# Attention pairs taken two at a time, and lighter helpers around them

## The diff under test

- In attention the steps come in twos. An odd step makes the scores of its pair and then the transposes of pairs j-3 and j-2; an even step makes scores and then the value products of pairs j-4 and j-3. `score` and `prob` have 8 parts instead of 4.
- The rank matmuls take fp32r operands. VectorE reads the rank from PSUM, picks the chosen expert's position and weight, and converts it; GpSimd has fewer steps left before each scatter.
- The low halves of the first expert's weights are made by VectorE in 8 parts of 512 columns for each matrix.
- The first three weight loads come in quarters of 512 KB. The zero fill of `y_sorted` goes in pieces of one slot on SyncE's queue, one behind each tile's loads.
- TensorE, VectorE and ScalarE read the number of slots ahead of the first slot, and slot 1 stands outside the loop.
- The dense part has 4 output buffers.

```diff
-        out_sb = [at("out_sb0", [P, DM], F32, misc + 6 * KB), at("out_sb1", [P, DM], F32, misc + 44 * KB)]
+        out_sb = [at("out_sb0", [P, DM], F32, misc + 6 * KB), at("out_sb1", [P, DM], F32, misc + 44 * KB),
+                  at("out_sb2", [P, DM], F32, 128 * KB), at("out_sb3", [P, DM], F32, 130 * KB)]
...
-        score = at("score", [P, 4, COLS], F32, att + 36 * KB)
-        prob = at("prob", [P, 4, COLS], F32, att + 40 * KB)
+        score = at("score", [P, 8, COLS], F32, att + 36 * KB)
+        prob = at("prob", [P, 8, COLS], F32, misc + 33 * KB)
...
-        LAG_T, LAG_PV = 1, 2
-        LAG_DEN, LAG_COPY, LAG_LOGIT, LAG_CHOICE, LAG_X, LAG_RANK, LAG_REXP, LAG_FACTS, LAG_WEIGHT = 5, 5, 6, 7, 9, 9, 9, 10, 11
+        def turned(j):
+            return (j - 3, j - 2) if j % 2 else ()
+        def valued(j):
+            return () if j % 2 else (j - 4, j - 3)
+        LAG_DEN, LAG_COPY, LAG_LOGIT, LAG_CHOICE, LAG_X, LAG_REXP, LAG_RANK = 6, 7, 7, 8, 10, 9, 11
+        def there(jw, first, tail):
+            return (not first or jw >= 0) and (not tail or jw < BODY)
...
-        PARTS = 8
-        FIRST_PARTS = PARTS * (QT // 2 - 1)
+        FIRST_PARTS = 8
         FIRST_PART = HALF // FIRST_PARTS
-        def number_of_part(b, it, i):
-            return (it - b * (QT // 2) - 1) * PARTS + i
-        def stage1(engine, steps, end=2 * BODY + 1):
+        HIGH_AT, LOW_AT = (1, 3, 5, 6), (2, 4, 6, 7)
+        def first_part(b, it, start, i):
+            if b == 0:
+                return (0, 3 * it - 3 + i) if not start and i < 3 else None
+            if start:
+                return (0, 6 + i) if i < 2 else None
+            return 1, 4 * (it - T // 4 - 1) + i
...
+            def fill_slot(s):
+                sp.dma_start(y_sorted[bass.ds(s * P, P), :], zeros[:]).then_inc(s_fill, 16)
             for b in range(B):
                 for par in range(2):
                     load_tile(b, par, par, True, b * QT + par - 2 if b else None)
+                    if b:
+                        fill_slot(E + QT - 2 + par)
                 with sp.Fori(1, QT // 2) as it:
                     for par in range(2):
                         load_tile(b, 2 * it + par, par, False, b * QT + 2 * it + par - 2)
+                        if b == 0 and par == 0:
+                            sp.wait_ge(s_const, 6)
+                        fill_slot(E + b * QT + 2 * it + par - 2)
+            for s in range(E + T - 2, MAX_SLOTS):
+                fill_slot(s)
+            sp.wait_ge(s_fill, 16 * (MAX_SLOTS - E))
...
+            def load_quarter(n, i):
+                src = piece_source(n)
+                k = src.shape[1] // 4
+                o = i * (HALF // 4)
+                pool.dma_start(raw[:, n % 2, o:o + HALF // 4].rearrange("p (k n) -> p k n", k=k),
+                               src[:, i * k:(i + 1) * k, :]).then_inc(s_raw[n % 2], 16)
             pool.wait_ge(s_qk[0], 96)
-            load_piece(0)
-            pool.wait_ge(s_const, 7)
-            middle = (E + MAX_SLOTS) // 2
-            for par, (t0, t1) in enumerate(((E, middle), (middle, MAX_SLOTS))):
-                pool.dma_start(y_sorted[t0 * P:t1 * P, :].rearrange("(t p) n -> p t n", p=P),
-                               zeros[:].unsqueeze(1).broadcast_to([P, t1 - t0, ROW])).then_inc(s_scat[par], 16)
-            pool.wait_ge(s_pv, PAIRS + 1)
-            load_piece(1)
+            for i in range(4):
+                if i:
+                    pool.wait_ge(s_qkdone, 2 * i)
+                load_quarter(0, i)
...
+                G.tensor_tensor(sums[:, 0, 0:4], f[:, 2, 0:4], f[:, 2, 4:8], ALU.add).then_inc(s_place, 1)
+                pool.wait_ge(s_place, 4 * tt + 1)
+                G.tensor_tensor(sums[:, 0, 4:6], sums[:, 0, 0:2], sums[:, 0, 2:4], ALU.add).then_inc(s_place, 1)
+                pool.wait_ge(s_place, 4 * tt + 2)
+                G.tensor_tensor(sums[:, 0, 6:7], sums[:, 0, 4:5], sums[:, 0, 5:6], ALU.add).then_inc(s_place, 1)
+                pool.wait_ge(s_place, 4 * tt + 3)
                 pool.sem_inc(s_carry, 1)
                 G.tensor_scalar(denom[:, par, 1:2], sums[:, 0, 6:7], 1e-9, None, ALU.add).then_inc(s_place, 1)
-                pool.wait_ge(s_place, 6 * tt + 6)
+                pool.wait_ge(s_place, 4 * tt + 4)
                 pool.sem_inc(s_carry, 1)
-                G.tensor_scalar(denom[:, par, 0:1], sums[:, 1, 6:7], 1.0, denom[:, par, 1:2], ALU.add,
+                G.tensor_scalar(denoms[:, par, :], f[:, 0, :], 1.0, denom[:, par, 1:2], ALU.add,
                                 ALU.mult).then_inc(s_rden, 1)
-                G.tensor_copy(posi[:, par:par + 1], sums[:, 2, 6:7])
                 G.tensor_scalar(number[:, 1 - par:2 - par], number[:, par:par + 1], float(P), None, ALU.add)
+                pool.wait_ge(s_x, tt + 1)
+                pool.sem_inc(s_carry, 1)
                 G.tensor_copy(x_cur[:, par, DM + 1:ROW], number[:, par:par + 1]).then_inc(s_numbered, 1)
             def send(tt, par):
                 pool.wait_ge(s_numbered, tt + 1)
-                pool.wait_ge(s_rinv, tt + 1)
-                G.tensor_tensor(x_cur[:, par, DM:DM + 1], sums[:, 3, 6:7], denom[:, par, 1:2],
-                                ALU.mult).then_inc(s_weight, 1)
                 pool.wait_ge(s_weight, tt + 1)
+                pool.wait_ge(s_pos, tt + 1)
                 pool.sem_inc(s_carry, 1)
                 G.indirect_dma_start(
                     out=x_sorted, out_offset=bass.IndirectOffsetOnAxis(ap=posi[:, par:par + 1].bitcast(U32), axis=0),
                     in_=x_cur[:, par, :], in_offset=None).then_inc(s_scat[par], 16)
...
+            for it in range(T // 2):
                 for par in range(2):
+                    if it or par:
                         send(2 * it + par - 1, 1 - par)
+                    if 1 <= it <= T // 4 - 1:
+                        load_quarter(1, 2 * (it - 1) + par)
+                    elif it > T // 4:
+                        if it == T // 4 + 1 and par == 0:
+                            pool.wait_ge(s_first_lo[0], FIRST_PARTS)
+                        load_quarter(2, 2 * (it - T // 4 - 1) + par)
                     place(2 * it + par, par)
             send(T - 1, 1)
...
+                        nc.tensor.matmul(rank_ps, lower_r[:], chosen[:, par, :], start=True, stop=False)
+                        nc.tensor.matmul(rank_ps, ones_r[:], chosen_sum[:, par, :], start=False, stop=True).then_inc(s_rank, 1)
...
+                    for jw in turned(j):
+                        if there(jw, first, tail):
+                            bank = probT_ps[jw % 2]
+                            pe.wait_ge(s_exp, 2 * (BODY * it + jw) + 2)
+                            if not first or jw >= 2:
+                                pe.wait_ge(s_pc[jw % 2], PAIRS * it + jw // 2)
+                            for e in range(2):
+                                for x in range(COLS // P):
+                                    last = nc.tensor.transpose(bank[:, e * COLS + x * P:e * COLS + x * P + P],
+                                                               prob[:, (2 * jw + e) % 8, x * P:x * P + P], ident[:])
+                            last.then_inc(s_pT, 1)
...
+                    for jw in valued(j):
+                        if there(jw, first, tail):
+                            c, par = jw % PAIRS, (jw // PAIRS) % 2
+                            pe.wait_ge(s_pc[jw % 2], PAIRS * it + jw // 2 + 1)
+                            if c == 0 and (not first or jw >= 2 * PAIRS):
+                                pe.wait_ge(s_oc1, 2 * it + jw // PAIRS - 1)
+                            for x, values in enumerate((v_win, v_own)):
+                                for e in range(2):
+                                    last = nc.tensor.matmul(
+                                        o_ps[par][e * D:e * D + D, c * P:c * P + P],
+                                        values[:, par, (2 * c + e) * D:(2 * c + e) * D + D],
+                                        probT[:, jw % 2, e * COLS + x * P:e * COLS + x * P + P],
+                                        start=x == 0, stop=x == 1)
+                            last.then_inc(s_pv, 1)
...
+            pe.wait_ge(s_table, 1)
+            n = pe.value_load(table[0:1, 2 * SLOTS:2 * SLOTS + 1], min_val=E, max_val=MAX_SLOTS)
+            second = pe.value_load(table[0:1, 1:2], min_val=0, max_val=E - 1)
...
+            slot_up(1, second)
+            transpose_x(2)
+            slot_down(0, 0)
+            transpose_h(1)
+            with pe.Fori(2, MAX_SLOTS) as s:
...
+                    t = tile_at(j, LAG_COPY, first, tail)
+                    if t is not None:
+                        tt = 2 * it + t
+                        act.wait_ge(s_pv, PAIRS * tt + PAIRS)
+                        if not first or t:
+                            act.wait_ge(s_lg, tt)
```

(163 more changed lines are left out.)

74 lines of the change are left out of this document (12 added, 62 removed).

## The program it belongs to

```python
# q, k, v: (2, 8, 768, 64); n_global = 8, n_local = 96
scores = q @ k.T / sqrt(64) - slope[h] * dist              # per head
keep = (pos_k < n_global) | ((0 <= pos_q - pos_k) & (pos_q - pos_k < n_local))
a = softmax(where(keep, scores, -1e9)); x = a @ v          # -> 1536 tokens x 512
logits = x @ w_gate; e = argmax(logits)                    # 8 experts, one per token
gate = softmax(logits)[e] * sigmoid(x @ w_output_gate)[e]
y = gate * (relu(x @ w1[e]) @ w2[e])                       # 512 -> 1024 -> 512
out = ((y @ w_a) * (y @ w_b)) @ w_out                      # 512 -> 1536 -> 512
```

## Where the time went without the edit

| | us |
|---|---|
| median of three runs | 681.59 |
| the profiled execution | 686.94 |
| its span | 684.8 |
| first and last score matmul | 11.0 and 138.5 |
| first slot matmul | 167.2 |
| last output matmul | 673.6 |
| PE busy, 0 to 40 / 40 to 160 / 160 to 685 | 33.9 / 106.7 / 505.2 |
| granted TensorE clock, 20 to 40 / 40 to 80 / 80 to 160 / 160 to 200 | 0.83 / 1.00 / 0.91 / 0.87 |
| DVE busy, 40 to 80 | 28.7 |
| PE busy in the ranks (L602, L603) | 9.5 |

### One profiled run, no edit

How to read it: one execution, slowest core, us unless ns; L and a number is a source line. 1 busy time by engine, 2 the same in 40 slices (tenths; PEclk the granted TensorE clock), 3 DMA queues, 4 the chain that set the end, 5 groups by cost and what they waited for, 6 DMA issues and landing times.

```text
span 684.8 us, 11443 instructions
## 1 busy us (share of the span) xinstructions
PE 645.7 (94%) x3430; PEld 520.8 (76%) x3431; DVE 272.8 (40%) x603; ACT 261.8 (38%) x505; POOL 112.9 (16%) x253
## 2 busy tenths in 40 slices
PE   8799997977899999999999999999999999999994
PEld 7566665666688888888788888888888888888883
DVE  5567774754444645545642631113111112211110
ACT  2567664722446656465743621113211113211112
POOL 3025552562000000000220400001300001000002
PEclk9989998987899999999999999999999999999997
DMA  8954564216647466675692310000300000000001
GB/s 260 349 179 140 149 212 156 85 59 217 216 162 275 165 225 233 186 247 180 214 357 88 109 32 0 1 0 16 107 0 0 0 0 34 27 0 0 0 0 61
DMA packets 36023, 81.17 MB, mean 119 GB/s; under 512 B 2656, under 2 KB 14048, under 8 KB 35616
## 3 DMA queue, kind: packets, MB, share of 16 engines
q0 software_dynamic: 13296, 55.35, 23.2%
q1 hardware_dynamic: 22128, 24.49, 11.8%
q10 hardware_dynamic: 576, 1.05, 0.4%
HBM read 65.37 MB, written 15.51 MB: 118 GB/s over the span
## 4 chain that ended last, share of the span: by engine, by line
PE 82%; DMA 5%; DVE 4%; issue 4%; ACT 2%; POOL 2%; POOLq 0%; ACTq 0%; DVEq 0%; SPq 0%
PE wide L642 14%; PE wide L643 14%; PE wide L644 14%; PE bank L642 8%; PE bank L644 8%; PE bank L643 8%; PE bank L565 4%; PE bank L579 3%; PE wide L591 2%; DMA v_own<-v_in 2%; PE wide L548 2%; PE wide L670 1%; DMA raw<-wab_in 1%; DVE score L1010 1%; PE wide L615 1%
## 5 line engine op out<-in xcount | busy, mean ns | idle before, releaser
L642 PE MATMUL wide<-ffn_xT,wbuf 128*128 128x512 f32 x288 | 112.0, 389 | 0.0
L643 PE MATMUL wide<-ffn_xT,wbuf 128*128 128x512 f32 x288 | 112.0, 389 | 0.0
L644 PE MATMUL wide<-ffn_xT,wbuf 128*128 128x512 f32 x288 | 112.0, 389 | 0.0
L1155 DVE TENSOR_TENSOR prod<-wide,a_sb 128x512 f32<-128x512 f32 x36 | 24.9, 691 | 194.2 <-ACT a_sb L864 194.2
L1110 DVE TENSOR_TENSOR wbuf<-raw,wbuf 128x2048 f32 (+1 forms) x36 | 80.9, 2288 | 34.1 <-ACT wbuf L793 34.1
L864 ACT ACTIVATE a_sb<-wide 128x512 f32<-128x512 f32 x36 | 21.5, 597 | 188.3 <-PE wide L644 188.3
L793 ACT ACTIVATE wbuf<-raw 128x2048 f32 (+1 forms) x36 | 66.8, 1906 | 15.1 <-issue 7.4
L753 ACT ACTIVATE prob<-score,negmax 128x256 f32<-128x256 f32 x96 | 48.2, 503 | 57.7 <-DVE negmax L1010 56.5
L643 PEld LDWEIGHTS wide<-ffn_xT,wbuf 128*128 128x128 f32 x288 | 54.1, 188 | 11.3
L642 PEld LDWEIGHTS wide<-ffn_xT,wbuf 128*128 128x128 f32 x288 | 54.1, 188 | 11.2
L644 PEld LDWEIGHTS wide<-ffn_xT,wbuf 128*128 128x128 f32 x288 | 54.1, 188 | 11.2
(11 more groups left out here) (165 smaller groups left out, 1072.5 us busy)
## 6 DMA issues: line engine op xcount, KB each, us to landing
raw<-w_in POOLq DMA_DIRECT2D x16, 2048.0 KB, 9.8
raw<-wab_in POOLq DMA_DIRECT2D x3, 2048.0 KB, 9.3
k_sb<-k_in SPq DMA_DIRECT2D x12, 448.0 KB, 4.1
slot_x<-x_sorted SPq DMA_DIRECT2D x17, 257.0 KB, 2.7
y_sorted<-slot_y SPq DMA_DIRECT2D x16, 257.0 KB, 6.4
q_sb<-q_in SPq DMA_DIRECT2D x12, 256.0 KB, 3.0
v_own<-v_in SPq DMA_DIRECT2D x12, 256.0 KB, 3.0
v_win<-v_in SPq DMA_DIRECT2D x12, 192.0 KB, 2.6
```

The source lines that it names most:

```text
L642: nc.tensor.matmul(out, left[0], right[0], start=first, stop=False)
L643: nc.tensor.matmul(out, left[0], right[1], start=False, stop=False)
L644: return nc.tensor.matmul(out, left[1], right[0], start=False, stop=last)
L1155: V.tensor_tensor(prod[:, f % 2, :], ab_ps[f % 2][1], a_sb[:], ALU.mult).then_inc(s_g, 1)
```

## A guess before measuring

Bound by nearly full TensorE in attention, then latencies up to the first slot, then TensorE's matmuls. Gains 12 + 3 + 3 + 2.5, about 20, less 3, gave 17 us: 664 us, between 655 and 674.

## Measured

The edit saved 2.7% of the run time.

| | median us | runs | ratio to the kernel before, 95% interval |
|---|---|---|---|
| before | 681.42 | 4 (681.23 to 687.24) | |
| changed | 663.91 | 4 (662.79 to 665.80) | 0.9725 (0.9695 to 0.9756) |

The change made the kernel 17.5 us faster. On a second chip the same two kernels took 686.37 and 666.10 us, a ratio of 0.9707 (0.9652 to 0.9762). The kernel before varies more than its interval shows: over the three groups of runs in this study it took 681.2 to 689.5 us, the changed one 662.2 to 666.9.

What follows compares the result with a forecast made beforehand.

Steps and rivals of the forecast that it cites:

- Attention 12 us shorter: Attention: gains from loads, ranks and low halves, less 5 us of new waits and their clock, make it 12 us shorter.
- The gain from the loads: Attention: quarter loads and spread zero fill remove most of 13 us of TensorE idling and half clock around two `v_own` loads.
- The order as a pure cost: Attention: last value product only one step ahead of the tile reusing its buffers; 5 us of waits and clock set against gains.
- Low halves on VectorE, 1 us gained in attention: Attention: on VectorE they cost some 10 us in idle time, but no longer stretch its small steps; 1 us gained.
- Ranks in one pass, 3 us: Attention: rank matmuls hold TensorE 9.5 us; done in one pass they give 3 us back.
- Hand-over 3 us: Between attention and first slot: low halves leave the chain, placing shortens; warm-up matmuls and table values limit the gain to 3 us.
- Second slot 3 us: Second slot: its 2.0 us of issue goes, with 1 us of clock.
- end 2.5 us: Kernel end: the 2.7 us store ahead of the third output copy goes, 2.5 us gained in all.
- 3 us taken off for what falls off the path: Whole kernel: 3 us deducted from the summed gain of about 20 us, for gains that fall off the path.

## Looking back

### Why the total was right, and which steps were not

The main cause of the 17.5 us is attention, 11 to 13 us shorter (127.4 us before, 114.0 and 116.3 in two executions of the changed kernel), and two parts of the change carry it. The first is the weight loads in quarters with the zero fill spread, which took away the long stands in the load of a tile's values. Alone in the kernel before they shortened attention by 7.3 us; put back whole into the changed kernel they made it 8.6 to 10.8 us longer (675.6 us instead of 663.9 to 666.1). The second is the order of two pairs: with it undone alone the kernel took 676.8 us. That figure holds more than the order, since it brings a wait of 5.5 us of which the kernel before has 0.3 and the changed one nothing. Where the low halves are made by GpSimd that wait does not come up, and the old order costs 5.5 us of attention (117.9 against 112.4). The profiled executions of these kernels can be put in a row: 127.4 us of attention before, 120.1 with the loads and the fill, 117.9 with everything else but the order and the low halves, 112.4 with the order, 114.0 to 116.3 with the low halves moved to VectorE.

- **Attention 12 us shorter.** Right in size: 13.4 and 11.1 us. The gain from the loads, put at most of 13 us, was 7 to 11. The two waits on loads that held TensorE 7.1 us became five of 3.8 us in all, on a second chip four of 4.9. The prediction's 13 us came from a profiled execution some 5 us above the median of its kernel, and it did not take that off. It also put each stand beside a 2 MB weight load. At the first one that load was issued 1.5 us after the load of the values, with the zero fill still under way; and with loads and fill whole again in the changed kernel, the first stand of 7.4 us came with no weight load under way at all. How much the fill has in it was not tried apart.
- **The order as a pure cost (5 us of new waits and their clock).** This is the step that failed, by what it left out. The cost itself came: with the rest of the change in place TensorE waits nothing or 0.7 us for a tile's values in the old order, and 3.8 to 5.3 us in the new one. Behind the first of these waits the granted clock was 0.83 between 30 and 40 us in both executions of the changed kernel, and in one of them 0.91 between 40 and 60, which is by estimate some 3.5 us at half clock each time. What was missed is the gain. A block of eight transposes takes 0.95 us where two blocks of four take 1.25; sixteen value products take 1.05 instead of 1.18. By these blocks TensorE saves (0.30 + 0.13) x 2, 0.9 us a tile, an estimate of some 10 us in all. Over 80 us a matmul took 109 to 114 ns in every execution with the new order and 118 to 121 in every one with the old. The extra step between scores and transposes did remove 2.0 us of waits for ScalarE's probabilities, but new waits for scores and loads outweigh it. A clean tile went from 9.6-9.9 us to 9.2-9.7 although VectorE got more to do.
- **Low halves on VectorE, 1 us gained in attention.** Wrong in sign, as far as single executions show it. Put back on GpSimd, attention was 1.7 to 3.9 us shorter, little more than the 2.3 us between the changed kernel's own two; in the old order it was 7.0 us shorter, and there 5.5 us of waits went, those of the logits for VectorE's pick from the rank. Idle time of VectorE was not free, since TensorE waits for each pair's scores. That wait grew from 3.6 us in 11 places to 8.0 in 20, but with the halves on GpSimd it was still 6.0 in 19, so most of the growth comes with the new order. In the whole kernel the halves on GpSimd cost rather than gave: 668.9 us against 663.9 to 666.1, a difference not clear of noise. That they stretch VectorE's steps was read rightly: a step of 128x8 took 0.17 us alone and 1.29 beside GpSimd's subtractions. By the Trainium skill (SBUF — State Buffer, section on the two separate sides) a VectorE operation with two SBUF inputs and a GpSimd operation that reads SBUF share a port pair that one holds for a whole instruction. The trace agrees: two subtractions took 2.50 us together, and the step beside them ended 1.28 us behind their start, which is when, by half of 2.50, the first of the two ended.
- **Ranks in one pass, 3 us.** 0.54 to 0.31 us a tile, 2.8 us over 12 tiles, as put; counted from start to start they had held TensorE 6.5 us and not 9.5, the busy time of records that overlap. They were not undone alone.
- **Hand-over 3 us.** 2.1 to 2.5 measured. The reason given for its limit, the warm-up matmuls, was not the one: they end at 147.1 and the slot's rows come at 148.3. The placing came 6 us earlier relative to the zero pads and so runs beside them, and the scatter and the load behind it take 3.2 us longer together (9.97 against 6.75). That the pads cause this was not tested. The removal of the low halves from GpSimd seems to be what pays here: with them back the hand-over took 29.9 us instead of 26.3, in the old order 29.9 instead of 28.6.
- **Second slot 3 us, end 2.5 us.** The first was too low and the second too high. The slots gave 4.8 to 5.4 us. Slot 1 waits for its rows now (a load of 7.5 us beside a 2 MB weight load) and starts 10.1 us behind slot 0 instead of 12.5; its first 24 products take 5.6 us instead of 7.0, for before the first six ran at half clock (0.63 us each instead of 0.39). The end gave 1.6 us. The wait of the third output copy for a store (2.7 us in the chain) is gone, but GpSimd's four stores, one every 1.26 us, now stand last.
- **3 us taken off for what falls off the path.** No such loss was found: the stages of the two traces add up to 23.8 us. The gap to the 17.5 us of the medians is that one trace lies 5.5 us above its kernel's median and the other 1.1 below. So the 3 us stood in for something else, and that 664 us met 663.9 so closely is luck: a gain of the order left out, gains of the low halves and of the loads set too high, and slots set too low, nearly cancel.

### What to carry to other kernels

Where one engine is nearly full, count the order of its blocks too: runs of like blocks can be cheaper than alternating ones. When steps are moved, look which of them now fall into one step and wait for each other. Before using a stand in the trace as a price, compare the profiled execution's time with the median: if it is slower, part of what it shows may not be in the usual run; and look at all transfers under way, not only the largest. When a chain is shortened, look at what transfers it will now meet.

### What the runs showed of the hardware beyond that

- TensorE's time for a block depends on what stands before it. With the same 128x128 transposes and products at full clock, a matmul of attention averaged 109 ns in blocks of one kind twice as long, against 119 ns. Which part of the change from one block to the next costs the difference was not tried.
- A load of 256 KB stood 7.2 us in the chain beside the end of the zero fill and a 2 MB weight load, and 8.8 us beside another weight load. With quarter loads and the fill spread it stood 2.8 to 4.9 us in the changed kernel, but 5.4 and 7.2 in the kernel before. By the Trainium skill (DMA: Bandwidth & Descriptors, section on queues, rings and completion order) each DMA engine takes the queues it has work for in turn, a packet at a time. The trace agrees in that both queues move on together: between 99 and 109 us, around the stand of 8.8 us, the queue of the small loads moved 1.59 MB and that of the weight load 1.65 MB.
